# Making the x operands of a matmul unit at other places, with four more filler steps at the start

**Trace summary.** The page is one execution under the profiler, slowest core; times in us unless marked ns, Lnnn a source line. Parts: engine busy times, 40 slices in busy tenths (PEclk is TensorE's granted clock), DMA queues, the critical chain, the costliest instruction groups (busy, mean ns, idle before and its releaser), DMA issues.

```text
span 1587.7 us, 19921 instructions
## 1 busy us (share of the span) xinstructions
PE 1567.9 (99%) x7890; PEld 1336.2 (84%) x7890; DVE 1009.2 (64%) x948; ACT 851.2 (54%) x884; POOL 241.4 (15%) x267
## 2 busy tenths in 40 slices
PE   8999999999999999999999999999999999999999
PEld 7999999888888888888888888888888888888887
DVE  6887879447865687468855883376547823673364
ACT  4674675566445643764455545753545447534442
POOL 4330321012311131113212220012010000000000
PEclk9999999999999999999999999999999999999999
DMA  6889998765666676655656676656565775555554
GB/s 191 318 335 372 379 340 313 286 227 208 199 204 206 210 261 239 204 202 199 215 198 213 202 263 242 209 192 202 196 202 176 253 245 191 192 193 192 193 190 167
DMA packets 106843, 365.96 MB, mean 231 GB/s; under 512 B 11264, under 2 KB 17408, under 8 KB 104704
## 3 DMA queue, kind: packets, MB, share of 16 engines
q1 hardware_dynamic: 101440, 355.51, 64.3%
q10 hardware_dynamic: 5312, 9.18, 1.6%
HBM read 288.23 MB, written 76.41 MB: 230 GB/s over the span
## 4 chain that ended last, share of the span: by engine, by line
PE 91%; DVE 3%; DMA 2%; POOL 1%; ACT 1%; issue 1%; SPq 0%; ACTq 0%; POOLq 0%
PE a_ps L974 22%; PE a_ps L952 21%; PE b_ps L952 16%; PE b_ps L974 15%; PE a_ps L881 4%; PE a_ps L903 2%; PE t_ps L814 2%; PE b_ps L881 2%; PE t_ps L837 2%; PE t_ps L848 2%; PE t_ps L856 1%; POOL v_stage L730 1%; PE t_ps L903 1%; DMA v_stage<-vP 1%; PE b_ps L903 1%
## 5 line engine op out<-in xcount | busy, mean ns | idle before, releaser
L1483 DVE TENSOR_TENSOR sp_lo<-gq,sp_hi 128x2016 fp32r<-128x2016 f32 (+1 forms) x104 | 188.0, 1821 | 142.1 <-ACT sp_hi L1166 141.9
L974 PE MATMUL a_ps<-sp_hi,ring 128*128 128x504 f32 x1024 | 274.5, 389 | 0.0
L952 PE MATMUL a_ps<-xc_hi,ring 128*128 128x504 f32 x1024 | 274.4, 389 | 0.0
L730 POOL TENSOR_TENSOR v_stage<-v_stage 72x512 f32<-72x512 f32 (+4 forms) x120 | 142.3, 1186 | 815.6 <-DMA v_stage<-vP 457.3
L974 PEld LDWEIGHTS a_ps<-sp_hi,ring 128*128 128x128 f32 x1024 | 192.3, 188 | 40.2
L952 PEld LDWEIGHTS a_ps<-xc_hi,ring 128*128 128x128 f32 x1024 | 192.3, 188 | 39.4
L1166 ACT ACTIVATE sp_hi<-gq 128x2016 fp32r<-128x2016 f32 (+1 forms) x104 | 153.9, 1495 | 105.8 <-PE b_ps L974 57.5
L952 PE MATMUL b_ps<-xc_hi,ring 128*128 128x504 f32 x768 | 206.0, 390 | 0.0
L974 PE MATMUL b_ps<-sp_hi,ring 128*128 128x504 f32 x768 | 205.7, 389 | 0.0
L952 PE MATMUL a_ps<-xc_lo,ring 128*128 128x504 f32 x512 | 178.2, 393 | 0.0
L974 PE MATMUL a_ps<-sp_lo,ring 128*128 128x504 f32 x512 | 169.9, 394 | 0.0
(11 more groups left out here) (197 smaller groups left out, 2256.7 us busy)
## 6 DMA issues: line engine op xcount, KB each, us to landing
ring<-w_dram SPq DMA_DIRECT2D x448, 512.0 KB, 3.3
w_dram<-w_stage SPq DMA_DIRECT2D x32, 1024.0 KB, 6.4
w_dram<-ring SPq DMA_DIRECT2D x48, 512.0 KB, 6.0
w_raw<-weights SPq DMA_DIRECT2D x16, 1024.0 KB, 7.2
v_stage<-vP SPq DMA_DIRECT2D x30, 288.0 KB
q_sb<-qT SPq DMA_DIRECT2D x29, 288.0 KB, 4.3
out<-yb ACTq DMA_DIRECT2D x15, 504.0 KB, 5.4
gq<-xa_dram SPq DMA_DIRECT2D x3, 2016.0 KB, 10.0
```

Of the source, the lines that this page charges most:

```text
L730: nc.gpsimd.tensor_tensor(left, left, right, ALU.add).then_inc(partial, 1)
L952: last = nc.tensor.matmul(bank[:, half, 0:th], ring[:, place_of(n), at:at + P], xc_of((xc_hi, xc_lo, xc_hi)[way], th)[:, j, k, :], start=( ...
L974: last = nc.tensor.matmul(bank[:, m, 0:th], ring[:, place_of(n), at:at + P], split_of((sp_hi, sp_lo, sp_hi)[way], th, turn, 2 * c + half), ...
L1483: nc.vector.tensor_tensor(dst, src, hi, ALU.subtract).then_inc(dlo_ready, 1)
```

**Timings so far.**

- median of 3 runs: 1587.66 us (1586.96 to 1591.85)
- profiled execution, own time: 1589.46 us, span 1587.7 us
- TensorE matmul, busy: 1567.9 us (99%), 7890 matmuls
- VectorE / ScalarE / GpSimd, busy: 1009.2 / 851.2 / 241.4 us
- TensorE busy, 2.00 to 8.00 us: 5.95 us, granted clock 1.00
- granted clock, 10.60 to 12.00 us: 0.50
- granted clock, 274.00 to 276.00 us: 0.50
- VectorE busy, 200 to 240 us / 240 to 286 us: 29.41 of 40 / 41.16 of 46 us

**Reference program.**

```python
def _attn_ref(q, k, v):                       # 8 batches, 8 heads, 576 tokens, 64 columns
    k_p = k.reshape(B, H, Sp, pool, D).mean(axis=3)   # pool = 8, Sp = 72
    v_p = v.reshape(B, H, Sp, pool, D).mean(axis=3)
    scores = scale * np.matmul(q, k_p.transpose(0, 1, 3, 2))
    scores = scores - np.max(scores, axis=-1, keepdims=True)
    attn = np.exp(scores)
    attn = attn / (np.sum(attn, axis=-1, keepdims=True) + 1e-09)
    return np.matmul(attn, v_p)
# x = the heads side by side: 4608 tokens of 512, then two layer pairs
def _moe_ref(x, w_in, w_out, s, b):           # 512 -> 2048 -> 512
    r = np.maximum(x @ w_in, 0.0)
    return (s * (r * r) + b) @ w_out
def _moe2_ref(x, w_in, w_out):                # 512 -> 2048 -> 512
    h = x @ w_in
    return (h * (1.0 / (1.0 + np.exp(-h)))) @ w_out
```

**Modification.** The operands that the first unit's products 5 and 0 use are made at products 22 and 37 of layer 2 (they were at 46 and 44); both read the first half of the unit's tokens only. Operand 3 goes from 49 to 47, operand 1 from 51 to 56, operand 2 from 57 to 58, and operand 4 from 54 into slot 1 of the unit, where operand 6 was; operand 6 goes to slot 2. The difference for operand 4 is made with operand 1, not with operand 3. ScalarE's first copy over the old x now waits in step 1 instead of step 0 of the unit. Some attention steps of the first 128 slots move by one to three slots. Four more filler steps (each two matmuls on the identity) stand ahead of the first scores.

```diff
-FIRST_XORDER = (0, 5, 3, 1, 4, 2, 6)
+FIRST_XORDER = (5, 0, 3, 1, 2, 4, 6)
...
-FIRST_XR = (44, 46, 49, 51, 54, 57)
+FIRST_XR = (22, 37, 47, 56, 58)
 FIRST_X = (64, 106)
...
 FIRST_TURNS = (
     (2, 2, 3, 4, 5, 7, 11, 16),
-    (11, 11, 11, 11, 14, 17, 19, 21),
-    (19, 19, 20, 21, 22, 24, 25, 27),
+    (11, 11, 11, 11, 15, 17, 19, 21),
+    (19, 19, 19, 21, 22, 24, 25, 27),
     (28, 28, 30, 30, 30, 34, 36, 37),
-    (64, 66, 67, 68, 69, 71, 72, 76),
-    (73, 73, 75, 77, 78, 80, 83, 87),
+    (64, 65, 67, 68, 69, 71, 72, 76),
+    (73, 73, 75, 77, 78, 83, 84, 88),
     (83, 84, 85, 86, 87, 91, 92, 93),
-    (94, 94, 95, 96, 96, 98, 99, 100),
+    (94, 94, 95, 96, 96, 99, 100, 101),
 )
...
-    ("warm", 16), ("scores", 0), ("warm", 6), ("scores", 1), ...
+    ("warm", 20), ("scores", 0), ("warm", 6), ("scores", 1), ...
...
             def part_up(ph, g, j):
-                if ph == 0 and g == 0 and j == 0:
-                    act.wait_ge(xlo_ready, NPROD - 1)
+                if ph == 0 and g == 0 and j == 1:
+                    act.wait_ge(xlo_ready, x_position(0, 2))
                     act.wait_ge(xcomb, 4)
-                elif ph % 2 == 0 and g == 0 and j == 0:
+                elif ph and ph % 2 == 0 and g == 0 and j == 0:
...
-                if slot == 1 and (ph % 2 or ph == 0):
+                if slot == 1 and ph % 2 or slot == 2 and ph == 0:
                     xhi(ph, 6)
+                elif slot == 1 and ph == 0:
+                    xhi(ph, 4)
...
-                if slot == 1 and (ph % 2 or ph == 0):
+                if slot == 1 and ph % 2 or slot == 2 and ph == 0:
                     xlo(ph, 6)
+                elif slot == 1 and ph == 0:
+                    xlo(ph, 4)
...
                 xlo(ph, op)
                 if op == (0 if ph else 3):
                     xsum(ph, 1)
-                    xsum(ph, 4)
+                    if ph:
+                        xsum(ph, 4)
                 elif op == 1:
+                    if ph == 0:
+                        xsum(ph, 4)
                     xsum(ph, 2)
```

More of the change, by code:

```diff
@@ L269 @@
 FIRST_TENSOR = [
-    ("warm", 16), ("scores", 0), ("warm", 6), ("scores", 1), ("warm_a", 8), ("scores", 2), ("turn0", 0), ("turn1", 0),
+    ("warm", 20), ("scores", 0), ("warm", 6), ("scores", 1), ("warm_a", 8), ("scores", 2), ("turn0", 0), ("turn1", 0),
     ("values", 0), ("turn0", 1), ("scores", 3), ("turn1", 1), ("values", 1), ("turn0", 2), ("warm_b", 5), ("warm_t", 6),
```

**After the run.** The kernel needs nearly the same time, 0.33% less.

| | before | after |
|---|---|---|
| median (13 runs each) | 1588.31 us (1585.87 to 1593.26) | 1582.34 us (1579.51 to 1586.78) |
| ratio of the times | | 0.9967, 95% interval 0.9955 to 0.9979 |
| profiled execution, own time and span | 1589.46 us, 1587.7 us | 1585.97 us, 1584.1 us |
| TensorE: first plain product starts | 39.1 us | 37.2 us |
| TensorE: first product of the first unit starts | 286.2 us | 277.7 us |

The medians lie 5.97 us apart, the ratio stands for 5.2 us (3.3 to 7.1 by its interval). The profiled execution of after was 3.6 us slower than the median of its kernel; the last line of the table says where.

A forecast was written before the change was run, and what follows sets the result against it. TensorE was taken to set the time, busy 1567.9 of 1587.7 us. The terms 5.0 + 1.2 + 1.0 - 0.5 = 6.7 us less gave 1581.0 us, 1577.5 to 1586.0 in 8 of 10 cases.

The forecast's parts named there:

- the two smaller gains of the sum: Full clock for the first scores at the start, 1.2 us, and shorter third-layer waits from retimed attention turns, 1.0 us.
- new costs: In the unit, the operand made there puts 1.2 us on VectorE; the second half of x lands late; 0.5 us counted.
- The pause and the clock behind it: End of third layer product set: TensorE's 3.2 us wait for VectorE's low weight half, then 1.8 us at low clock.
- The change moves all five away from that stretch: Before TensorE's pause: two low halves and three differences of x on VectorE, about 5.9 us, leave; all 5.0 us return.
- The early operands had slack: The two earliest operands use slots in which VectorE and ScalarE have slack; no separate size given.
- The fillers: Before the first scores: four more fillers cost nothing; if the clock stays up, 1.35 us return, 1.2 counted.
- The retimed turns: Third layer: retimed attention turns shorten waits such as those before transposes, about 2.0 us, half counted, 1.0 us.

**Why the prediction was right in its total, and which of its steps failed.**

**The forecast** was 1581.0 us from 1587.7, 6.7 us less; measured were 1582.34 us and 5.97 us less, by the ratio 5.2 us (3.3 to 7.1). Main cause: moving the x operands alone gave 0.9964 of the time (5.7 us), the same as the whole change (0.9967) within the intervals. Inside it the cause is the place of five VectorE steps, the low halves of operands 3 and 1 and three differences of x. They stood between the landing of the last weight set and its second low half, and TensorE waited 3.2 us for that half. The total is right by more than this cause: the two smaller gains of the sum (1.2 and 1.0 us) are not shown by any run, and without them and the 0.5 us of new costs 1582.7 us would have been forecast. The noise cannot tell the two forecasts apart, so how near 1581.0 came is in part luck.

**The pause and the clock behind it: 3.2 + 1.8 = 5.0 us forecast, and found in the traces.** With the change the wait is absent, and the 48 matmuls behind it take 6.32 us instead of 8.15, which is 1.83 us. The granted clock in before read 1.00 up to the pause and 0.50 (1.2 GHz) from 274 to 276 us; in after it read 1.00 over that stretch. The Trainium skill (TensorE: Matmul & The Clock Gate, "What's actually happening") says that TensorE's clock is set by how busy it has been lately and has only a half and a full rate; the two readings agree with that. The fall is not there in every execution. Of 50 runs of before in the experiments, six had a mean granted clock of 1.000 over the execution, rounded to three places, which leaves room for at most 0.8 us of full-speed time lost to the clock, where the fall behind the pause cost 1.8 us in the profile. In time, the kernels without the pause gained 3.0 to 5.7 us by their ratios.

**"The change moves all five away from that stretch": right, and the part that matters is small.** With operands 0 and 5 left where they were and the rest moved, the pause was gone and the time 0.9970 (2.7 to 7.0 us less). With only operand 3 made two products sooner and operand 1 five later, and operands 4 and 2 behind it, the pause was gone too, at 0.9981 (1.3 to 4.8 us less). With operands 0 and 5 alone made early, from half the tokens, the pause was 2.6 us and the time 1.0000 of before: those steps lay ahead of the weights' landing, and VectorE's wait for the weights grew from 1.8 to 3.0 us in their place. The early operands had slack, as forecast, but no gain of theirs shows in any run: moving the late ones alone (0.9970) and moving all (0.9964) agree within the intervals.

**The fillers: 1.2 us forecast, not shown. This is the step that failed.** The forecast took the slow first scores of the one profile (2.74 us for 1.46 at full clock) as the rule, and the pause of 2.39 us ahead of them as the cause. Five other kernels with 16 fillers were profiled: their first scores took 1.46 to 1.47 us after pauses of 1.5 to 2.8 us, and in four of them the first plain product started at 36.5 to 37.6 us, as it did with 20 fillers (36.9 and 37.2 us; 39.1 us in before). In the fifth the granted clock was 0.50 later, from 20 to 25 us, and the product started at 38.7 us. With the four fillers alone the time was 0.9999 of before, 2.7 us less to 2.4 us more, so the times do not exclude 1.2 us. The clock speaks against it: the mean granted clock was 0.998 or lower in 4 of 10 runs with the fillers and in 20 of 50 runs of before. Whether fillers move a fall at the start to another place stays open, as only profiled executions show where a fall lies.

**The retimed turns: 1.0 us forecast, not shown by themselves.** Of 2.0 us of waits before transposes 1.2 went in the trace. But with the turns alone the time was 0.9996 of before, 2.1 us less to 1.0 us more. TensorE reached the pause near 270 us 1.5 us sooner, counted from the first plain product; 0.6 us of that made the pause longer (3.8 for 3.2 us), and the matmuls behind it took 9.17 us for 8.15. With the pause gone the turns could count. The stretch of plain products was 2.9 us shorter in the trace of the whole change than in that of the x operands alone, and 2.1 us of it are waits: 1.1 before transposes, 0.6 for VectorE's last copy of results, 0.4 for a transfer. The two ratios (0.9967 and 0.9964) do not tell them apart.

**New costs: 0.5 us forecast.** The operands made in the unit cost TensorE nothing: in the unit's first 50 us it waited only 0.2 us for an attention step, as before. Ahead of the unit a cost can show: with the x operands alone moved TensorE waited 1.5 us for VectorE's last copy of results, with only their order changed 1.8 us, for 0.9 us in before and with the whole change. ScalarE waited 1.0 us for the second half of the tokens ahead of operand 3, and 2.4 us for the last weights behind it, where in before it waited 3.6 us for the weights: the new wait lies in the old one.

**Given back later in one trace; the cause is open.** In the profiled execution of after, TensorE reached the unit 8.5 us sooner and the end only 3.6 us sooner. From the unit's start to the end it took 1306.4 us; before and the six experiments took 1301.5 to 1303.1 us. The chain of waits of after shows one GpSimd chain that ended late:

```profile
704.98 2.37 POOL v_stage L730
707.35 0.07 issue
707.42 2.83 POOL vp L768
710.25 0.04 issue
710.29 0.80 PE t_ps L848 x4
711.08 4.13 PE b_ps L974 x12
715.21 2.91 PE a_ps L974 x12
718.12 0.55 PE t_ps L837 x5
718.67 2.73 PE a_ps L974 x12
```

TensorE waited 1.8 us for the pooled values, and the next two products took 4.13 and 2.91 us for 2.73 each. That accounts for 1.8 + 1.6 = 3.4 us; another wait for pooled values, near 518 us, was 1.5 us, where in before the longest was 0.6. None of the three kernels with late x operands moved but without the new turns and fillers shows such a wait (at most 1.0 us), so the x operands alone do not bring it in these traces. That it comes from the whole change is not excluded, since that was profiled once. Its mean granted clock was 1.000 in 6 of 13 runs, which took 1580.8 us on average, the forecast's time, and 0.997 to 0.999 in the other seven, which took 1584.9 us; with the x operands alone it was 1.000 in nine of ten, which took 1583.8 us on average beside a kernel before that was 1.5 us slower in that comparison. So a lower clock in half of the runs goes with 4 us more, and where it falls in them, and whether the turns or the fillers bring it, is not shown.

**What to carry to other kernels.**

Ask of each step on the feeding engine whether it stands between the arrival of the data and the operand that TensorE waits for; here, moving two steps from ahead of that arrival gave nothing. A wait removed ahead of a longer pause can go into that pause, so remove the last-ending one first. Before paying against a slow clock seen in one profile, take a second profile: the slow first scores stood in one of six.

**What the runs showed of the hardware that was not expected.**

**The clock's fall does not follow the pause's length alone.** Pauses of 2.75, 2.67 and 2.60 us ahead of the first scores were followed by full clock, one of 2.39 us by 0.50. In the middle of the kernel, a pause of 1.8 us (708 to 710 us in after) was followed by 0.51 from 712 to 714 us, and every pause of 2.6 to 3.8 us near 270 us by slow matmuls: 8.13 to 9.17 us for 48, against 6.32.

**GpSimd's small operations stretched beside VectorE.** The last step of the pooled values, 72 x 128 elements, has a median of 0.46 us over its 20 executions and took 2.8 us near 708 us in after (the longest in each of the other seven traces was 2.54 us) while VectorE ran two 1008-column steps with both inputs in SBUF, the on-chip memory. The four GpSimd rows from the landing of the values to the last pooled value took 9.9 us there (from 700.38 us) and 4.7 us in before (from 705.98 us). Timeline of after, VectorE first, then GpSimd:

```profile
703.02 4.00 DVE L1470 TENSOR_TENSOR gq<-gq 128x1008 f32<-128x1008 f32 x2
...
707.61 2.31 DVE L1485 TENSOR_TENSOR sp_lo<-gq,sp_hi 128x1008 fp32r<-128x1008 f32 x2
```

```profile
704.98 2.36 POOL L730 TENSOR_TENSOR v_stage<-v_stage 72x128 f32<-72x128 f32 x1
707.42 2.81 POOL L768 TENSOR_TENSOR vp<-v_stage,vp 72x128 fp32r<-72x128 f32 x1
```

The Trainium skill (SBUF — State Buffer, "Who interferes with whom") says that a VectorE instruction with two SBUF inputs contends with a GpSimd instruction that reads SBUF. The overlap in these rows agrees; no run here took the VectorE steps away, so the cause of the stretching was not tried.
